# Attention's head: GpSimd, not VectorE, adds the constant to the softmax's sums of the first twelve units

### Which function is being tuned?

```python
scores = np.where(mask, scores + bias[None], -1000000000.0)
scores = scores - np.max(scores, axis=-1, keepdims=True)
attn = np.exp(scores)
attn = attn / (np.sum(attn, axis=-1, keepdims=True) + 1e-09)
return np.matmul(attn, v).astype(np.float32)
```

### What does the change do?

The addition of 1e-9 for units 0 to 11 (`LEAD - 1` = 12 of them) is issued by GpSimd. It waits for the exponentials of the unit and, because `total_eps` has four slots, for the reciprocal of the unit four before. VectorE waits for the same semaphore as ever ahead of the reciprocal. Three of the additions stand ahead of GpSimd's wait for the mask, nine behind its cast and two memsets. Unit 12 and all later ones stay as they were.

```diff
                 pool.memset(ones[:], 1.0).then_inc(ones_set, 1)
+                def add_eps(i):
+
+                    pool.wait_ge(exp_done, i + 1)
+                    if i >= HP:
+                        pool.wait_ge(inverted, i - HP + 1)
+                    pool.tensor_scalar(total_eps[:, i % HP, :], total[:, i % HP, :], EPS, None, ALU.add
+                                       ).then_inc(eps_added, 1)
+
+                for i in range(3):
+                    add_eps(i)
                 pool.wait_ge(seam_in, 16)
                 pool.tensor_copy(seam[:], seam_f).then_inc(seam_cast, 1)
                 pool.memset(one[:], 1.0).then_inc(const_done, 1)
                 pool.memset(seen[:], 0.0).then_inc(const_done, 1)
+                for i in range(3, LEAD - 1):
+                    add_eps(i)
                 pool.wait_ge(const_in, CONSTS * 16)
...
                 def normalise(i):
                     keys, hp = keys_of(i // HP)[0], i % HP
-                    dve.wait_ge(exp_done, i + 1)
-                    dve.tensor_scalar(total_eps[:, hp, :], total[:, hp, :], EPS, None, ALU.add).then_inc(eps_added, 1)
+                    if i >= LEAD - 1:
+                        dve.wait_ge(exp_done, i + 1)
+                        dve.tensor_scalar(total_eps[:, hp, :], total[:, hp, :], EPS, None, ALU.add
+                                          ).then_inc(eps_added, 1)
                     dve.wait_ge(eps_added, i + 1)
                     dve.reciprocal(inv[:, hp, :], total_eps[:, hp, :]).then_inc(inverted, 1)
```

### What does the profiler show before the change?

One profiled execution on the slowest core, in us unless ns is written; L12 is line 12 of the kernel. 1 busy time (PEld: TensorE's weight loads), 2 busy tenths in 40 slices (PEclk: granted clock), 3 DMA queues, 4 the chain that ended last, 5 costly groups with the idle time before them and its releaser, 6 DMA issues.

```text
span 1059.5 us, 18148 instructions
## 1 busy us (share of the span) xinstructions
PE 1037.1 (98%) x5837; PEld 900.2 (85%) x5838; DVE 657.4 (62%) x1955; ACT 483.2 (46%) x994; POOL 118.0 (11%) x122
## 2 busy tenths in 40 slices
PE   8799999999999999999999999999999999999997
PEld 4588888898888888889888888888879889889896
DVE  6888767776877776764657755545545435536422
ACT  6776656665556555544445232333323323233211
POOL 0000000200010020020021011211121111111211
PEclk8999999999999999999999999999999999999999
DMA  6666754655554242232364524452423515324312
GB/s 183 173 190 200 242 166 140 186 170 171 169 172 125 85 154 86 71 101 79 120 229 162 177 71 154 130 171 77 160 97 107 187 64 187 127 70 136 113 50 100
DMA packets 76618, 147.08 MB, mean 139 GB/s; under 512 B 12029, under 2 KB 12797, under 8 KB 76417
## 3 DMA queue, kind: packets, MB, share of 16 engines
q1 hardware_dynamic: 67584, 125.95, 37.8%
q0 software_dynamic: 8960, 20.21, 5.4%
HBM read 125.13 MB, written 46.78 MB: 162 GB/s over the span
## 4 chain that ended last, share of the span: by engine, by line
PE 91%; DVE 4%; ACT 2%; issue 2%; DMA 1%; SPq 0%; DVEq 0%; POOL 0%; POOLq 0%; ACTq 0%
PE bank L1323 24%; PE bank L1325 23%; PE bank L1324 23%; PE bank L1484 8%; PE bank L1304 3%; PE bank L1291 2%; PE bank L1270 1%; PE bank L1492 1%; PE bank L1271 1%; PE bank L1418 1%; PE bank L1425 1%; DVE x_sc L860 1%; ACT x_sc L622 1%; DVE k_lo L848 1%; PE bank L1342 1%
## 5 line engine op out<-in xcount | busy, mean ns | idle before, releaser
L1323 PE MATMUL bank<-w_hi,g_hi 128*128 128x512 f32 x312 | 127.6, 409 | 1.4 <-DVE g_lo L1208 1.2
L1325 PE MATMUL bank<-w_hi,g_lo 128*128 128x512 f32 x312 | 122.7, 393 | 0.0
L1324 PE MATMUL bank<-w_lo,g_hi 128*128 128x512 f32 x312 | 122.0, 391 | 0.0
L680 ACT ACTIVATE relu<-bank 128x384 f32<-128x384 f32 x96 | 47.2, 491 | 151.5 <-PE bank L1325 151.5
L915 DVE SCALAR_TENSOR_TENSOR relu<-relu,sb_scale 128x384 f32<-128x384 f32 x96 | 59.2, 617 | 66.1 <-ACT relu L680 66.0
L544 POOL DMA_INDIRECT rows_scratch<-x,slot x36 | 39.3, 1090 | 501.3 <-DVE x L996 492.2
L781 ACT ACTIVATE g_hi<-bank 128x384 fp32r<-128x384 f32 x56 | 27.5, 491 | 141.6 <-PE bank L1325 141.6
L1175 DVE SCALAR_TENSOR_TENSOR g_lo<-bank,g_hi 128x384 fp32r<-128x384 f32 x56 | 31.2, 557 | 72.6 <-ACT g_hi L781 72.4
L622 ACT ACTIVATE x_sc<-x_sc,least 128x256 f32<-128x256 f32 (+1 forms) x144 | 69.9, 488 | 12.9 <-DVE least L860 12.6
L791 ACT ACTIVATE relu<-bank 128x512 f32<-128x512 f32 x34 | 20.3, 598 | 115.8 <-PE bank L1484 115.8
L909 DVE TENSOR_TENSOR w_now_lo<-stage_a,w_now_hi 128x1024 fp32r<-128x1024 f32 x48 | 58.7, 1224 | 19.1 <-ACT w_now_hi L674 18.8
(11 more groups left out here) (215 smaller groups left out, 2776.4 us busy)
## 6 DMA issues: line engine op xcount, KB each, us to landing
stage_a<-in_w_first SPq DMA_DIRECT2D x92, 256.0 KB, 3.0
stage_a<-in_w_second SPq DMA_DIRECT2D x92, 256.0 KB, 3.2
qk_raw<-in_qk SPq DMA_DIRECT2D x144, 128.0 KB, 2.7
y_scratch<-in_blank SPq DMA_DIRECT2D x13, 768.0 KB, 6.5
stage_b<-in_w_first SPq DMA_DIRECT2D x28, 256.0 KB, 3.0
stage_b<-in_w_second SPq DMA_DIRECT2D x28, 256.0 KB, 3.8
rows_scratch<-in_blank SPq DMA_DIRECT2D x8, 774.0 KB, 6.6
rows<-rows_scratch SPq DMA_DIRECT2D x8, 774.0 KB, 6.8
```

Of the source, the lines that this page charges most:

```text
L680: act.activation(relu[:, (t * C1 + c) % GR, :], h_bank[c % 2][:, 0:TOK1], ACT.Relu).then_inc(relu_ready, 1)
L1323: pe.matmul(psum, lh, rh, start=(first and n == 0), stop=False)
L1324: pe.matmul(psum, lh, rl, start=False, stop=False)
L1325: done = pe.matmul(psum, ll, rh, start=False, stop=(last and n == len(pairs) - 1))
```

### How fast was the old version?

| what | value |
|---|---|
| time, median of 3 (lowest to highest) | 1060.98 us (1060.34 to 1061.49) |
| time of the profiled execution, its span | 1061.32 us, 1059.5 us |
| TensorE busy over the span | 98% |
| VectorE busy over the span | 62% |
| ScalarE busy over the span | 46% |
| GpSimd busy over the span | 11% |
| from 30 to 38 us: TensorE, VectorE, ScalarE busy of 8 us | 5.43, 7.62, 5.56 us |
| from 80 to 100 us: the same, of 20 us | 19.93, 16.30, 12.72 us |

### Faster or slower?

About level: a run takes 0.18% less time than it did.

| | kernel before | changed kernel |
|---|---|---|
| time, median of 14 runs each (lowest to highest) | 1060.95 us (1059.82 to 1062.00) | 1058.88 us (1057.95 to 1060.75) |
| ratio, with its 95% interval | | 0.9982 (0.9974 to 0.9990) |
| time of the profiled execution, its span | 1061.32 us, 1059.5 us | 1059.56 us, 1057.6 us |

The account below looks back on a forecast made before the run. VectorE was taken to pace the head: seven chained additions of 0.20 us give 1.4 us, 1.3 us after the last unit's handover, the seam effects mostly cancelling. Forecast 1059.6 us, range 1058.4 to 1060.9.

Parts of the forecast that it names:

- The head: First stretch, units 0 to 11: seven chained additions, 1.4 us, less the last unit's handover, leave a gain of 1.3 us.
- The step that failed: After 54 us: TensorE nearly gapless, so the head's shift should reach the end whole, unless later DMA waits swallow it.
- VectorE sets the pace, an addition is worth 0.20 us: Beats of the head: VectorE runs without a gap, each add takes 0.20 us of its queue; twelve leave, at most 2.4 us.
- Seven additions lie on the chain, 1.4 us; those at 36.52 and 39.03 do not: Chain passes through adds in seven beats, 15.4 to 34.1 us: 1.4 us; from 35.08 it runs over TensorE, later adds gain little.
- GpSimd is in time, except for the last unit: Head: over a microsecond for GpSimd's addition and two handovers; last unit without slack, costing the add or some 0.1 us more.
- The doubled subtraction and the late addition of unit 3 roughly cancel: Seam cast at 18.59: avoiding its overlap may win some 0.2 us; unit 3's addition, delayed until about 19.5, eats most.
- The strongest way to the other side, GpSimd's additions holding up VectorE by 0.3 us a beat: Seven chained head beats: GpSimd's additions slow or hinder VectorE, giving back the gain and adding 0.7 us, 1061.7 us.

Follow-up runs that it names:

- no addition: Kernel before with the addition of 1e-9 left out for units 0 to 11 and nothing given to GpSimd: 1057.64 us, ratio 0.9976.
- GpSimd's additions alone: Kernel before, VectorE's twelve additions kept, plus twelve unused additions of the same shape on GpSimd: 1062.05 us, ratio 1.0012.

### Why was the prediction right, and where it was not?

The time forecast, 1059.6 us (1058.4 to 1060.9), held the measured 1058.88 us. But of the gain, the mechanism forecast explains 0.5 of 1.9 us in the first pair of profiles and 0.9 of 2.5 us in the second. The head was forecast at 1.3 us and gave less, the rest came where nothing was forecast, and the two misses offset each other: that the middle of the forecast lies 0.7 us from the measured time is in part luck. The step that failed is the one that carried the head's gain unchanged to the end.

**Main cause.** Both kernels were profiled twice. Two things make the gain, and in both pairs of profiles the second is the larger.
- The head: VectorE's queue is 0.20 us shorter in the beats that it paces. Between the second profiles of the two kernels, where TensorE's granted clock was full from 30 to 36 us, the reciprocal of unit 10 came 1.31 us earlier and that of unit 11 0.80 us earlier (39.85 to 39.05 us), 0.94 us if the 0.14 us are added by which the changed kernel's data happened to come later.
- VectorE's program is twelve instructions shorter, which moved a pause of its issue near 603 us (0.40 us to 0.05 us) and let the last block of rows land sooner (4.88 us to 3.66 us from issue to use). Together 1.57 us in that pair of profiles.

The second part was tested with idle memsets of one column at the start of VectorE's program, where it waits for its data. With twelve of them in the changed kernel, as many instructions as in the kernel before, the pause was back, the load took 4.01 us from issue to use, and the time was 1060.38 us, ratio 0.9995 (0.9986 to 1.0004), against 0.9982 and 0.9986 for the change itself: 1.0 to 1.4 us by these ratios, whose intervals overlap. With 24 of them in the kernel before the pause went to 0.05 us, and the time was 0.65 us less, ratio 0.9994 (0.9985 to 1.0003). From unit 11 to the last block's matmuls the traces give 0.8 us for the twelve memsets (0.41 us ahead of the changed kernel's first profile, then 0.37 us behind it) and 1.05 us for the 24 (0.31 us behind the second profile of the kernel before, then 0.74 us ahead). So the size is loose, 0.65 to 1.4 us, while the pause follows the length in each of ten profiles.

The lead of 0.92 us at 580 us and the 1.57 us won after it add up to the 2.5 us between those two spans (1058.9 and 1056.4 us); the medians show 1.8 to 2.1 us. The times alone do not confirm the head's share: with the program's length restored 0.26 us of the gain were left, where the head's lead asks for 0.9 us, within the interval's 1 us to either side.

TensorE's clock is no rival for the whole: among the runs whose mean granted clock was 0.995 or more, the changed kernel took 1058.28 us and the kernel before beside it 1060.06 us (7 and 27 runs), among those below it 1059.26 and 1060.77 us (4 and 6 runs).

Point by point:
- *VectorE sets the pace, an addition is worth 0.20 us.* Right. The beats went from 2.51 to 2.31 us. Two further additions in each beat lengthened it to 2.78 us.
- *Seven additions lie on the chain, 1.4 us; those at 36.52 and 39.03 do not.* Right in kind. By the reciprocal of unit 10 the lead was 1.31 us, at unit 11, behind TensorE's and ScalarE's work, 0.80 us: less than the 1.3 us forecast for the head.
- *GpSimd is in time, except for the last unit.* Right. For units 4 to 10 VectorE never waited. For unit 11 it took 0.33 us from the end of the exponentials to the reciprocal, 0.23 us before: 0.10 us more, as said.
- *The doubled subtraction and the late addition of unit 3 roughly cancel.* Half right. In the first pair the doubling went (0.85 to 0.43 us) and a wait of 0.68 us came. In the second profile of the kernel before the cast began 0.18 us behind the subtraction (18.46 against 18.28), which kept its 0.43 us, so between the second profiles only the wait (0.32 us) was left. With that addition ahead of the cast the kernel took 1058.09 us for 1058.40 and the reciprocal came at 18.95 for 19.44 us. The Trainium skill, "SBUF — State Buffer", section "Who interferes with whom", says that a VectorE instruction with two SBUF inputs contends with a GpSimd instruction that reads SBUF, and that the one which starts first blocks the other. By that rule the traces agree: the subtraction took 0.85 and 0.97 us where the cast began first (18.59 against 18.73, 18.16 against 18.19) and 0.43 us where it began second (the cast then took 0.82 us for 0.72), the bias instruction, which reads PSUM and one SBUF tile, kept its 0.42 us, and in the changed kernel's first profile GpSimd's additions took 0.48 us where they came just behind a subtraction (23.21 against 23.19), which kept its 0.43 us, and 0.21 or 0.22 us elsewhere. It is not subtractions alone that the cast can hold up: with 24 idle memsets at the start of the kernel before, it doubled the scaling of unit 3, which reads one tile and a column (0.94 us for 0.48).
- *A shift of the head reaches the end whole.* This is the step that failed. From unit 11 to 580 us it did, nearly: the lead was 0.80 us and then 0.92 us. At 603 us it grew by 0.35 us and at the last load by 1.2 us, at places where nothing of the source had changed. The forecast looked only for a loss there, and had no term for the program's length.
- *The strongest way to the other side, GpSimd's additions holding up VectorE by 0.3 us a beat.* It did not come: with twelve additions of GpSimd beside the old ones the beats stayed at 2.51 us.

What stays open is how the shorter program acts. That it does was shown by the memsets, which changed nothing else of the program, for the pause in both directions, for the load less clearly: with the twelve memsets it took 4.01 us from issue to use, between the 3.66 and 4.88 us of the second profiles. An 8 KB packet of an instruction queue lay inside the slow loads of the rows in four of four profiles and inside the quick ones in none of six, but that the packet itself slows the load was not tried. Near the pause it is similar: in the four profiles with the 0.40 us such a packet came 1.6 to 2.1 us behind the start of the subtraction at 603 us, in the other six none did within 10 us behind it. The Trainium skill, "Runtime: NRT & Kernel Launch", section "Instruction fetch mechanics", says that each engine's instructions are streamed in by a DMA queue of its sequencer in blocks, and that a taken branch out of the blocks at hand stalls. Both places lie in or beside loops over blocks of rows, which fits; the page calls the cost of crossing a block mostly hidden, and here 0.35 us of pause and up to 1.2 us of a late load were on the chain; that either is such a crossing no run here shows.

### What carries over to other kernels?

Moving a small instruction off the engine that paces a stretch is worth its slot in that queue (0.20 us here) times the beats in which the chain really passes through it, if the other engine's queue holds nothing slow ahead of it: put the small work ahead of a wait for data, not behind. Where changes of 0.1 to 0.2% are judged, compare against a kernel of equal program length, for instance with idle instructions at the start, before the gain is put down to the idea. And take a second profile of both kernels: at the end of the head two profiles of the kernel before differed by 0.87 us, and two of the changed kernel by 1.13 us.

### What did the runs show of the hardware that was not expected?

- Twelve VectorE instructions more at the start of the changed kernel (1955 for 1943) took a pause at 603 us from 0.05 to 0.40 us and a load issued near 1046 us from 3.26 to 3.51 us (issue to last packet); 24 more at the start of the kernel before (1979 for 1955) took the pause from 0.40 to 0.05 us and the load from 4.09 and 4.39 to 3.17 us.
- TensorE's clock fell to the lower of its two levels a second time in some heads: the mean from 30 to 36 us was 0.72 in the first profile of the changed kernel, in that with no addition and in that with twelve memsets, 0.73 in that with GpSimd's additions alone, and 1.00 in the others. Where it fell the lead at unit 11 was smaller, 0.54 us against 1.67 us between the first profile of before and the two of the changed kernel; 0.31 us of this difference was there at unit 10. It also came with VectorE's old queue, so I can't put it down to the change.
- An addition of two columns that does not wait for the instruction ahead of it cost VectorE 0.07 us of its queue, and one that waits for it 0.20 us; each takes 0.16 or 0.17 us by itself.
